# Shifting the steps of the interleaved attention tiles, and moving two of four PSUM copies from ScalarE to VectorE

## What was changed

The constants move: the bases of tiles 4 to 7 from 7, 23, 39, 55 to 10, 25, 40, 55, those of tiles 8 to 11 from 3, 19, 35, 51 to 2, 17, 32, 50; the four `normalise` from offsets 3, 3, 5, 5 to 3, 4, 5, 6; the spread of `rstd`, `scale_x` and `x_high` one step earlier; the block sums of the second batch to other steps. The copy of the next key window stands at offset 4, ahead of that step's `normalise`, instead of 8. The copies of pairs 1 and 3 out of `PT` go from ScalarE's list to VectorE's, in the later tiles, where they stand behind `invert_sums` of the step and ahead of the sums and of the MLP's work. `x_low` stands ahead of `invert_sums`.

```diff
--- before.py
+++ after.py
@@ -49,13 +49,13 @@
     ZEROS = 4
 
     S_AT, M_AT, E_AT = (0, 2), (0, 1, 2, 3), (1, 2, 3, 4)
-    I_AT, N_AT, WINDOW_AT, T_AT, PV_AT = (3, 5), (3, 3, 5, 5), 8, (5, 6, 7, 8), 10
-    SQ_AT, XG_AT, RED_AT, ONES_AT, EPS_AT, POW_AT, SPREAD_AT = 10, 11, 11, 12, 12, 12, 14
-    XN_AT, HI_AT, LO_AT = 15, 15, 16
-
-    BASES = ((7, 23, 39, 55), (3, 19, 35, 51), ())
-    K_AT = (29, 31, 32, 36)
-    VSUM_AT, V_TURN_AT = (14, 16, 18, 20), 41
+    I_AT, N_AT, T_AT, PV_AT = (3, 5), (3, 4, 5, 6), (5, 6, 7, 8), 10
+    SQ_AT, XG_AT, RED_AT, ONES_AT, EPS_AT, POW_AT, SPREAD_AT = 10, 11, 11, 12, 12, 12, 13
+    XN_AT, HI_AT, LO_AT = 14, 15, 16
+
+    BASES = ((10, 25, 40, 55), (2, 17, 32, 50), ())
+    K_AT = (28, 29, 30, 31)
+    VSUM_AT, V_TURN_AT = (14, 15, 16, 17), 41
 
     with ExitStack() as ctx:
         def sem(name):
@@ -656,7 +656,7 @@
                     scale_g(tau)
                 for tau in at_step(c, s, HI_AT):
                     x_high(tau)
-                for j in range(NPAIR):
+                for j in (0, 2):
                     for tau in turns_at(c, s, j):
                         copy_pT(tau, j, PT)
                 for j in range(NPAIR):
@@ -871,11 +871,14 @@
                 for j in range(NPAIR):
                     for tau in at_step(c, s, M_AT[j]):
                         mask_pair(tau, j, SC)
+                for tau in at_step(c, s, LO_AT):
+                    x_low(tau)
                 for g in range(2):
                     for tau in at_step(c, s, I_AT[g]):
                         invert_sums(tau, g)
-                for tau in at_step(c, s, LO_AT):
-                    x_low(tau)
+                for j in (1, 3):
+                    for tau in turns_at(c, s, j):
+                        copy_pT(tau, j, PT)
                 for j in range(NPAIR):
                     if c == 0 and s == VSUM_AT[j]:
                         sum_v(1, j)
@@ -1117,12 +1120,12 @@
             window_k(TILES)
             for c in range(NC):
                 for s in range(STEPS):
+                    for tau in at_step(c, s, M_AT[-1] + 1):
+                        if tau + 1 < NT:
+                            window_k(tau + 1)
                     for j in range(NPAIR):
                         for tau in at_step(c, s, N_AT[j]):
                             normalise(tau, j)
-                    for tau in at_step(c, s, WINDOW_AT):
-                        if tau + 1 < NT:
-                            window_k(tau + 1)
                     for tau in at_step(c, s, POW_AT):
                         inverse_rms(tau)
                     if s < QUARTERS and s % 4 == 0 and (c > 0 or s // 4 + AHEAD >= EARLY):
```

## The program it belongs to

```python
def _attn_ref(q, k, v):                       # B 2, H 8, S 768, D 64
    block, window = (32, 16)
    nb = S // block
    scale = 1.0 / np.sqrt(D)
    k_sum = k.reshape(B, H, nb, block, D).max(axis=3)
    v_sum = v.reshape(B, H, nb, block, D).mean(axis=3)
    scores_l = scale * np.matmul(q, k.transpose(0, 1, 3, 2))
    mask_l = np.abs(pos[:, None] - pos[None, :]) < window
    scores_s = scale * np.einsum('bhsd,bhnd->bhsn', q, k_sum)
    scores_s = scores_s + np.log(block)
    scores_l_m = np.where(mask_l, scores_l, -1000000000.0)
    scores_all = np.concatenate([scores_l_m, scores_s], axis=-1)
    scores_all = scores_all - np.max(scores_all, axis=-1, keepdims=True)
    a = np.exp(scores_all)
    a = a / (np.sum(a, axis=-1, keepdims=True) + 1e-09)
    return np.matmul(a, np.concatenate([v, v_sum], axis=2))

def _moe_ref(x, w_gate, w_val, w_out, rms_g): # 1536 tokens, 512 -> 1536 -> 512
    rms = np.sqrt(np.mean(x * x, axis=-1, keepdims=True) + 1e-06)
    xn = x / rms * rms_g
    g = xn @ w_gate
    silu = g * (1.0 / (1.0 + np.exp(-g)))
    return silu * (xn @ w_val) @ w_out

def _moe2_ref(x, w_in, w_out, s, b):          # 512 -> 2048 -> 512
    r = np.maximum(x @ w_in, 0.0)
    return (s * (r * r) + b) @ w_out

# output = _moe2_ref(_moe_ref(attention, tokens x heads * D))
```

## Baseline

| what | us |
|---|---|
| median of 3 runs | 653.8 |
| the profiled execution, its span | 654.13, 652.3 |
| TensorE matmul, busy | 641.8 (98%) |
| VectorE, busy | 382.3 (59%) |
| ScalarE, busy | 207.1 (32%) |
| GpSimd, busy | 180.1 (28%) |
| TensorE from 70 us on: all its waits | 1.3, for `sq_sum` of VectorE, at 76.36 |
| mean of a `w_hi` on GpSimd, of a `w_lo` on VectorE | 1.087, 1.393 |
| mean of half a `normalise` on GpSimd | 0.478 |
| TensorE's granted clock in all 40 slices | 9 tenths or more |

### One profiled run, no edit

How to read it: one execution, slowest core, us unless ns; L and a number is a source line. 1 busy time by engine, 2 the same in 40 slices (tenths; PEclk the granted TensorE clock), 3 DMA queues, 4 the chain that set the end, 5 groups by cost and what they waited for, 6 DMA issues and landing times.

```text
span 652.3 us, 8786 instructions
## 1 busy us (share of the span) xinstructions
PE 641.8 (98%) x3240; PEld 525.1 (80%) x3240; DVE 382.3 (59%) x673; ACT 207.1 (32%) x508; POOL 180.1 (28%) x248
## 2 busy tenths in 40 slices
PE   8899999999999999999999999999999999999998
PEld 5689777878888888878787888888888888888886
DVE  7976878664577423766665567732366653477510
ACT  4864353532344001454434134400122210144100
POOL 5842431424211111314323321111211122211110
PEclk9999999999999999999999999999999999999999
DMA  9562433143233434233112433242432234233301
GB/s 309 169 241 70 170 105 111 48 124 123 81 111 96 134 97 165 65 101 118 49 51 80 133 93 97 97 130 96 131 98 90 72 109 131 81 97 98 96 1 64
DMA packets 29850, 70.70 MB, mean 108 GB/s; under 512 B 8176, under 2 KB 10864, under 8 KB 29808
## 3 DMA queue, kind: packets, MB, share of 16 engines
q1 hardware_dynamic: 28080, 66.99, 32.3%
q10 hardware_dynamic: 1728, 3.15, 1.3%
HBM read 66.98 MB, written 3.15 MB: 108 GB/s over the span
## 4 chain that ended last, share of the span: by engine, by line
PE 91%; DVE 4%; issue 2%; POOL 1%; DMA 1%; ACT 1%; SPq 0%; DVEq 0%; POOLq 0%
PE mlp L346 22%; PE mlp L347 21%; PE mlp L348 21%; PE scores L457 3%; PE scores L456 3%; PE scores L458 3%; PE scores L289 2%; PE turns L308 2%; PE attn_out L457 2%; PE turns L457 2%; PE attn_out L458 2%; PE attn_out L456 2%; PE turns L456 2%; PE turns L458 2%; POOL probs L1036 1%
## 5 line engine op out<-in xcount | busy, mean ns | idle before, releaser
L755 DVE TENSOR_TENSOR w_lo<-w_raw,w_hi 128x1024 fp32r<-128x1024 f32 x108 | 150.0, 1393 | 90.9 <-POOL w_hi L1063 90.9
L346 PE MATMUL mlp<-x_hi,w_hi 128*128 128x512 f32 (+1 forms) x512 | 197.9, 387 | 0.0
L1063 POOL TENSOR_SCALAR w_hi<-w_raw 128x1024 fp32r<-128x1024 f32 x108 | 117.1, 1087 | 287.9 <-PE mlp L348 199.5
L347 PE MATMUL mlp<-x_lo,w_hi 128*128 128x512 f32 (+1 forms) x512 | 192.8, 377 | 0.0
L348 PE MATMUL mlp<-x_hi,w_lo 128*128 128x512 f32 (+1 forms) x512 | 192.8, 376 | 0.0
L346 PEld LDWEIGHTS mlp<-x_hi,w_hi 128*128 128x128 f32 x512 | 96.4, 188 | 20.0 <-issue 3.4
L348 PEld LDWEIGHTS mlp<-x_hi,w_lo 128*128 128x128 f32 x512 | 96.3, 188 | 17.9
L347 PEld LDWEIGHTS mlp<-x_lo,w_hi 128*128 128x128 f32 x512 | 96.5, 188 | 15.9
L1036 POOL TENSOR_SCALAR probs<-probs,row_inv 128x184 f32<-128x184 f32 x96 | 44.2, 478 | 84.4 <-DVE row_inv L795 84.4
L856 DVE SCALAR_TENSOR_TENSOR elem<-elem,s_col 128x512 f32<-128x512 f32 x48 | 43.4, 909 | 34.6 <-ACT elem L632 34.6
L346 PE MATMUL mlp<-hid_hi,w_hi 128*128 128x512 f32 x144 | 58.2, 404 | 0.0
(11 more groups left out here) (123 smaller groups left out, 788.8 us busy)
## 6 DMA issues: line engine op xcount, KB each, us to landing
w_raw<-in_w_up SPq DMA_DIRECT2D x60, 512.0 KB, 3.5
w_raw<-in_w_down SPq DMA_DIRECT2D x24, 512.0 KB, 3.5
w_raw<-in_w_down SPq DMA_DIRECT2D x24, 384.0 KB, 2.9
kT<-in_k_t SPq DMA_DIRECT2D x8, 400.0 KB, 5.8
qT<-in_q_t SPq DMA_DIRECT2D x12, 256.0 KB, 3.9
v_all<-in_v_t SPq DMA_DIRECT2D x8, 384.0 KB, 7.0
out<-elem ACTq DMA_DIRECT2D x12, 256.0 KB, 2.1
v_a<-in_v_win SPq DMA_DIRECT2D x12, 128.0 KB, 3.3
```

The costliest lines, as they stand in the source:

```text
L346: pe.matmul(acc, wh, hi, start=first, stop=False)
L347: pe.matmul(acc, wh, lo, start=False, stop=False)
L755: dve.tensor_tensor(w_lo[n % RING][:, :, :], w_raw[n % RING][:, :, :], w_hi[n % RING][:, :, :].bitcast(F32), ALU.subtract).then_inc(w_lo_r ...
L1063: pool.tensor_scalar(w_hi[n % RING][:, :, :], w_raw[n % RING][:, :, :], 1.0, 0.0, ALU.mult, ALU.add).then_inc(w_hi_ready, 1)
```

## Forecast, written ahead of the run

TensorE was taken to bound the kernel, so new waits add in full: seven tiles at about 1.1 us give 7.5 us, less 2 us won, plus 5.5 us. That gave 659.3 us, between 653.0 and 665.5.

## Measured

The kernel now needs 0.58% more time.

The changed kernel takes 657.77 us (median, 656.97 to 658.0) against 653.79 us for the kernel before: a ratio of 1.0058, with a 95% interval of 1.0045 to 1.0070, so 4.0 us slower. (Of the small moves, the text above has one wrong: `x_high` stays at offset 15; the spread goes from 14 to 13 and `scale_x` from 15 to 14, as the diff shows.)

The account below looks back on a forecast made before the run.

Parts of the forecast that it names:

- That TensorE bounds the kernel and every wait adds in full: TensorE, busy 50.00 of 50 us where tiles are woven in: any new wait of it adds in full.
- What is won: Tile 4, between 60 and 80 us: later base and packed sums remove most of two waits, minus 1.5 to 2 us.
- The wait of 1.3 us for `sq_sum`: Tile 4's `mean_squares` at 76.36 us waits 1.3 us, as V's block sums precede `sq_sum` on VectorE; mostly removed.
- The wait of 0.7 us ahead of the first turn of tile 4: Tile 4's first turn waits some 0.7 us; the later base and packed sums should remove most of it.
- The copies on VectorE at about 1.1 us in each of seven tiles, 7.5 us in all: Tiles 4 to 7, 9 to 11: pair 1's copy waits behind `w_lo` or sums, delaying pair 2; 7.5 us lost.
- The strongest way to the other side: VectorE, busy 33.03 of 50 us, reaches the copies in time; only 2 us won, 652.0 us; chance of faster 0.17.

## Looking back

### Why the prediction was right, and where it was not

The forecast was 659.3 us, slower by 5.5 us, in a range of 653.0 to 665.5. The kernel took 657.77 us, slower by 4.0 us. The direction and the frame were right; the term that carried the sum named the wrong place. That the number came near is in good part luck: the copies on VectorE were priced about 6 us too high, and the waits for GpSimd and the earlier spread, some 4 us, were not in the sum.

**The main cause of the loss** is that the other parts of the change spend the slack between two attention operations on TensorE, and together they cost about 5 us, while the new starting steps win about 1. The kernel before with only the new starting steps and the new places of the K maxima and V sums (and `scale_x` one step earlier, which they need) took 652.59 us, 1.0 us less than the kernel before. From there to the changed kernel are 5.2 us. Undone one at a time in the changed kernel, the earlier window copy gives back 2.8 us (654.96), the VectorE copies of pairs 1 and 3 give back 1.5 (656.31), and the earlier spread 1.0 (656.72). The traces, from a turn at 40 us to the last instruction, give 2.6, 1.2 and 1.2 us of 4.9. That the three fill the gap so well does not show that they are all of it: the first two share one place, turn 2 of tile 7 (3.17 us after turn 1, 2.52 with only the window copy put back, 1.72 with only the copies put back).

The window copy is the largest: 0.72 us of GpSimd work between `normalise` 0 and `normalise` 1, the scaling of the probabilities of the first two pairs of heads, which GpSimd must finish before TensorE transposes them (turns 0 and 1). In tiles 5 and 9 a `w_hi` stands there too, because the new base puts it behind `normalise` 0 and because the change moved `normalise` 1 one step later, past it. `normalise` 1 then meets on VectorE the `w_lo` that this `w_hi` has released, in tile 9 also the `hid_lo` behind it (a second VectorE instruction with two SBUF inputs), and is held up by them: its two instructions took 1.39 and 0.89 us in tile 9 instead of 0.42 each. In tile 9 this stretched the distance from turn 0 to turn 1 from 1.62 to 3.14 us; with only the window copy put back it was 2.00. The move of the `normalise` steps (offsets 3, 3, 5, 5 to 3, 4, 5, 6) is a part of the cause that no run undid by itself, so its own share stays open; with the new starting steps and the old offsets turn 1 was in time (1.72 us).

**That TensorE bounds the kernel and every wait adds in full** was right. TensorE's busy time stayed at 642 us (641.8, 642.1), and the growth of the tiles, 5.3 us, less the 1.0 us won at the beginning gives the measured 4.0 to 0.3 us; the waits are passed on but for about 0.1 us behind each late spread.

**What is won**, forecast at 1.5 to 2 us, came to 1.0 up to the scores of tile 5 (1.7 with the new starting steps alone, without the copies on VectorE). The wait of 1.3 us for `sq_sum` went. The wait of 0.7 us ahead of the first turn of tile 4 did not: 0.72 us as before, since the later base keeps the same number of short steps between its scores and its first turn. And tile 4 got a new wait for the copy on VectorE (turn 1 to turn 2 took 2.38 us; 1.65 with the copies back on ScalarE).

**The copies on VectorE at about 1.1 us in each of seven tiles, 7.5 us in all, is the step that failed.** Putting them back on ScalarE won 1.5 us, not 7.5. They cost in tiles 4 and 7 (0.7 and 1.45 us) and at most 0.1 us elsewhere. The price of one where it strikes was well sized; the number of tiles was not. In tiles 6 and 10 the forecast let the `w_lo` ahead of the copy take 1.3 to 2.72 us, the latter as beside two large GpSimd operations. It took 1.43: beside the short `normalise` instructions it was the `w_lo` that got through and GpSimd that stood (one of them took 1.39 us instead of 0.42). And pair 2 was due later than was worked out, 5.4 us after the first `normalise` of tile 6 (118.51 to 123.93) and not 4.84, a distance of the kernel before in tile 5. The copy ended 5.2 us after it, and turn 2 was 0.1 us late. In tile 5 the copy was late, at 95.5 us, but turn 1 had been held up until 94.65 by `normalise`, which hid it.

**The waits for GpSimd were not in the sum as waits of their own.** The forecast used the longer GpSimd list only to place the `w_lo`. It did not ask whether `normalise` 1 reaches turn 1 in time, nor what the `w_lo` does to GpSimd. In the result these are the larger half: 0.95 us (tile 5), 1.4 us (tile 9) and 0.6 us (tile 8, whose `normalise` 0 runs beside a `w_lo`; that one comes with the new starting step alone).

**The earlier spread was not priced at all.** It takes one of two steps from the chain in which TensorE sums the squares (`mean_squares`), VectorE adds a constant (`add_eps`), GpSimd takes the root (`pow`) and TensorE spreads the result. The `pow` takes 0.55 us alone and took 1.45 in the tiles where a `w_lo` begins right behind `add_eps`; there the spread came 2.30 us after `mean_squares` instead of 1.62. Put back, 1.0 us was won.

**The strongest way to the other side**, that VectorE reaches its copies in time and only the gain remains (652.0 us), holds in part: in tiles 5, 6, 9, 10 and 11 the copies cost 0.1 us or nothing, though in tile 5 only because turn 1 was late already. It missed, as the forecast did, that GpSimd would be late. A kernel like it exists: the new starting steps without the other parts took 652.59 us.

The length of GpSimd's list and the `w_lo` that runs beside it could be separated in one tile only. With each `w_lo` of the up projection one step later in VectorE's list the kernel took 660.55 us, since the collisions went elsewhere (the `pow` of two more tiles took 1.45 us); but in tile 5, where the `w_lo` then began 1.0 us after `normalise` 1, turn 1 was in time again (1.71 us after turn 0), with the same `w_hi` and window copy ahead of it. In tile 9 the two were not separated, because the `w_lo` waits for the same `w_hi`. There only the rows speak: `normalise` 1 began late enough to meet the `w_lo`, but without being stretched it would have been done at 295.6 us, 0.3 before turn 1 was due, so neither makes the wait alone. With the old starting steps and the rest of the change kept, the waits of tiles 5, 8 and 9 on GpSimd were gone, but turn 2 of tile 4 waited 2.42 us for its copy on VectorE (and TensorE then ran at the lower clock for about three microseconds; two of five executions were spared, by their mean clock, and took 657.3), and turn 3 of tiles 8 to 10 was 0.5 us late behind the moved `normalise` 3; the kernel took 658.63 us.

### What to carry to other kernels

Where one engine is full, write down for each hand-over to it the slack in us, and take from it everything the change puts into the chain on any engine, the queue ahead of each link included: here turn 1 was due 1.72 us after turn 0, and 0.72 us of GpSimd work in the wrong place was the dearest part of the change. When VectorE works on two SBUF inputs beside GpSimd, price both directions. An operation that is released by GpSimd's own last result can start just when GpSimd goes on, if VectorE is idle: here moving the `w_lo` in VectorE's list did not move it in time in tile 9. A change of many constants is best split: here the new starting steps alone were 1.0 us faster than the kernel before, and the parts packed with them cost 5. One of them, the move of `normalise`, still has no price of its own.

### What the runs showed of the hardware

- A GpSimd `pow` on one element per partition takes 0.55 us alone. Beside a `w_lo` (VectorE, two SBUF inputs, 1.21 us) begun 0.16 us before, it took 1.45 us and ended 0.40 us after the `w_lo` did (310.60 against 310.20). Beside a shorter VectorE instruction of the same kind, 0.68 us, begun 0.16 us before, it took 0.92 us, and ended 0.40 us after that one (282.31 against 281.91).
- It goes both ways, and who stands longer went with what GpSimd had in its list. A `w_lo` (1.21 us alone) took 2.72 us in tile 5 of the kernel before, beside the window copy (0.72 us) and then a `w_hi` (1.06 us) that began 0.6 us after the `w_lo` had. It took 1.71 us beside the window copy followed by short `normalise` instructions, and 1.43 beside these alone; the `normalise` instruction that ran into it took 1.39 us instead of 0.42, and 1.90 where a second two-input VectorE instruction followed directly. Why the `w_hi` went ahead of the waiting `w_lo` and a `normalise` did not is not shown.
- TensorE's granted clock was 1.00 (its higher level, 2.4 GHz) in every stretch shown of the kernel before and of the changed one, so their difference is not clock. In one variant (the old starting steps with the rest of the change) TensorE waited 2.42 us in one piece (busy 1.05 of the 3.00 us from 66 to 69), and the granted clock then fell to 0.50, which is 1.2 GHz, for about three microseconds (0.50 from 69 to 71 us, 0.69 from 71 to 73, 1.00 after that); matmuls of 256 columns began 0.21 us apart instead of 0.12. A single wait of 1.26 us in the kernel before was followed by 1.00. So the wait of 2.42 us cost more than itself: of five executions of this variant three had a mean clock of 0.997 and took 658.6 to 659.1 us, two had 1.000 and took 657.3.
